# Weight sums for the second MLP spread over the whole first MLP, and its chunk loops written out

## The edit

The 18 units keep their work and their order, but unit t now stands on ScalarE and VectorE in step 4 + 3t (steps 4, 7, ..., 55), on POOL behind `w_ring` of step 6 + 3t, and on SP between the attention loads: `load(i)` comes at every even step, then in every third step the store of unit t and the load of unit t + 2; the first two units are loaded before step 0. `load_xr(0)` stands behind the store of unit 16 (step 52), the stores of x2 one step into the next chunk. The loops over chunks 1 and 2 are written out on TensorE, ScalarE, VectorE and SP.

```diff
 PREP_UNITS = 2 * PAIRS2
-PREP_AT = 3 * STEPS
+PREP_EVERY, PREP_FROM = 3, 3
...
+        def prep_at(s):
+
+            t, rest = divmod(s - PREP_FROM, PREP_EVERY)
+            return t if rest == 0 and 0 <= t < PREP_UNITS else None
...
-            for f in range(W_SLOTS, STEPS):
-                w_ring(0, f)
-            for s in range(STEPS, CHUNKS * STEPS):
+            for s in range(W_SLOTS, CHUNKS * STEPS):
                 w_ring(s // STEPS, s % STEPS)
-                t = s - PREP_AT - W_SLOTS
-                if 0 <= t < PREP_UNITS:
-                    weight_sums(t)
+                if prep_at(s - W_SLOTS) is not None:
+                    weight_sums(prep_at(s - W_SLOTS))
...
-            for i in range(FIRST_UNITS // 2 + 1, HALVES - 2 * per_turn):
-                load(i)
-            store_x2(0)
-            with sp.Fori(1, 3) as c:
-                for i in range(HALVES - 2 * per_turn, HALVES - per_turn):
-                    load(i - per_turn, c)
-                store_x2(c)
+            load(FIRST_UNITS // 2 + 1)
             load_weights(0)
             load_weights(1)
-            for t in range(PREP_UNITS):
-                store_weights(t)
-                if t + 2 < PREP_UNITS:
-                    load_weights(t + 2)
-                if t == 10:
-                    store_x2(3)
-                if t == 12:
+            for s in range(CHUNKS * STEPS):
+                i = s // 2 + FIRST_UNITS // 2 + 2
+                if s % 2 == 0 and i < HALVES:
+                    load(i)
+                t = prep_at(s - 1)
+                if t is not None:
+                    store_weights(t)
+                    if t + 2 < PREP_UNITS:
+                        load_weights(t + 2)
+                if s % STEPS == 1 and s > STEPS:
+                    store_x2(s // STEPS - 1)
+                if s == (CHUNKS - 1) * STEPS + 4:
                     load_xr(0)
...
-            chunk(0, RING_AT)
-            with pe.Fori(1, 3) as c:
-                chunk(c, (c - 1) * CHUNK)
-            for c in range(3, CHUNKS):
+            for c in range(CHUNKS):
                 chunk(c, (start_of(c) + RING_AT) % RING)
...
-                    if isinstance(s, int) and 0 <= s - PREP_AT - 1 < PREP_UNITS:
-                        weights_hi(s - PREP_AT - 1)
+                    if prep_at(s - 1) is not None:
+                        weights_hi(prep_at(s - 1))
...
-            chunk(0)
-            with act.Fori(1, 3) as c:
+            for c in range(CHUNKS):
                 chunk(c)
-            chunk(3)
-            chunk(4)
```

More of the change, by code:

```diff
@@ L506, in load_wc @@
                                  wprep[g % PAIRS2, :, u, :, a:a + w]).then_inc(wc_in[n % WC_SLOTS], 16)
-            per_turn = STEPS // 2
             load_qk(sp, 0)
@@ L1174, in chunk @@
                     split_wo(s, f)
-                    if isinstance(s, int) and 0 <= s - PREP_AT - 1 < PREP_UNITS:
-                        weights_lo(s - PREP_AT - 1)
+                    if prep_at(s - 1) is not None:
+                        weights_lo(prep_at(s - 1))
                     hidden(s, f, w)
@@ L1359, in _ @@
                 mix_lo(early(u))
-            chunk(0)
-            with dve.Fori(1, 3) as c:
+            for c in range(CHUNKS):
                 chunk(c)
-            chunk(3)
-            chunk(4)
             for g in range(ALL_PAIRS):
```

## What the kernel has to compute

```python
scores = (1 / sqrt(64)) * q @ k.T          # 4 batches, 8 heads, 576 tokens, head size 64
mask   = (rel >= 0) & (rel < 64)           # each query sees itself and 63 keys before it
x  = softmax(where(mask, scores, -1e9)) @ v          # -> (2304 tokens, 512)
x2 = (sigmoid(x @ moe_w_gate) * (x @ moe_w_val)) @ moe_w_out      # 512 -> 1536 -> 512
y  = ((x2 @ moe2_w_a) * (x2 @ moe2_w_b)) @ moe2_w_out             # 512 -> 1536 -> 512
```

## Baseline

| | |
|---|---|
| median of three runs | 1028.47 us (1027.4 to 1034.37) |
| profiled execution | 1028.18 us; from its first to its last instruction (span) 1026.4 us |
| busy: PE / PEld / DVE / ACT / POOL | 975.8 / 893.3 / 684.7 / 525.3 / 202.6 us |
| mean granted TensorE clock | 0.982 of full speed |
| DMA moved | 223.38 MB, 218 GB/s |
| share of the chain that ended last: PE / DMA / DVE / ACT / POOL / SP queue / issue | 77 / 7 / 4 / 3 / 3 / 3 / 2 % |

### Its profile

The page is one execution under the profiler, slowest core; times in us unless marked ns, Lnnn a source line. Parts: engine busy times, 40 slices in busy tenths (PEclk is TensorE's granted clock), DMA queues, the critical chain, the costliest instruction groups (busy, mean ns, idle before and its releaser), DMA issues.

```text
span 1026.4 us, 16438 instructions
## 1 busy us (share of the span) xinstructions
PE 975.8 (95%) x5700; PEld 893.3 (87%) x5700; DVE 684.7 (67%) x1496; ACT 525.3 (51%) x1014; POOL 202.6 (20%) x276
## 2 busy tenths in 40 slices
PE   5899999999799999999895899999999999999998
PEld 5799988888678887878685899999999999999998
DVE  5777776666476666887764775685857667664756
ACT  4777777575557575645543334442534434252332
POOL 3022221212021211766655500000000000010000
PEclk9899999999899999999999899999999999999999
DMA  9555544443353444899999948767688676786763
GB/s 215 142 138 146 138 139 126 124 120 109 113 139 95 124 113 124 288 356 329 346 331 367 334 152 335 297 225 266 231 316 289 234 277 224 262 300 233 262 230 118
DMA packets 150542, 223.38 MB, mean 218 GB/s; under 512 B 84928, under 2 KB 104384, under 8 KB 148160
## 3 DMA queue, kind: packets, MB, share of 16 engines
q1 hardware_dynamic: 135104, 171.99, 49.7%
q0 software_dynamic: 15360, 50.34, 15.2%
HBM read 179.83 MB, written 42.47 MB: 217 GB/s over the span
## 4 chain that ended last, share of the span: by engine, by line
PE 77%; DMA 7%; DVE 4%; ACT 3%; POOL 3%; SPq 3%; issue 2%; DVEq 0%; POOLq 0%; ACTq 0%
PE ps L729 12%; PE ps L730 12%; PE ps L731 12%; PE ps L615 10%; PE ps L617 10%; PE ps L616 10%; PE ps L578 3%; DMA p_raw<-in_moe_w_b 3%; PE ps L607 2%; DMA p_raw<-in_moe_w_out 2%; SPq L468 2%; ACT p_out L871 2%; PE ps L588 2%; DVE p_out L1134 2%; DMA out<-ost 1%
## 5 line engine op out<-in xcount | busy, mean ns | idle before, releaser
L615 PE MATMUL ps<-x_hi,gv_hi 128*128 128x384 f32 (+2 forms) x480 | 188.1, 392 | 14.7 <-DVE hid L1117 14.7
L617 PE MATMUL ps<-x_hi,gv_lo 128*128 128x384 f32 (+2 forms) x480 | 180.6, 376 | 0.0
L616 PE MATMUL ps<-x_lo,gv_hi 128*128 128x384 f32 (+2 forms) x480 | 179.9, 375 | 0.0
L729 PE MATMUL ps<-xc,wc 128*128 128x384 f32 x504 | 171.5, 340 | 0.0
L731 PE MATMUL ps<-xc,wc 128*128 128x384 f32 x504 | 170.5, 338 | 0.0
L730 PE MATMUL ps<-xc,wc 128*128 128x384 f32 x504 | 170.4, 338 | 0.0
L238 POOL DMA_DIRECT2D w_raw<-in_moe_w_gate x60 | 46.9, 782 | 358.8 <-DVE wo_lo L1108 344.1
L1204 DVE TENSOR_TENSOR tt<-ps,tt 128x384 f32<-128x384 f32 x108 | 59.4, 556 | 85.4 <-PE ps L731 85.0
L615 PEld LDWEIGHTS ps<-x_hi,gv_hi 128*128 128x128 f32 x480 | 92.7, 193 | 26.1 <-issue 16.2
L617 PEld LDWEIGHTS ps<-x_hi,gv_lo 128*128 128x128 f32 x480 | 92.4, 192 | 12.1
L616 PEld LDWEIGHTS ps<-x_lo,gv_hi 128*128 128x128 f32 x480 | 92.8, 193 | 9.7
(11 more groups left out here) (104 smaller groups left out, 1812.6 us busy)
## 6 DMA issues: line engine op xcount, KB each, us to landing
wc<-wprep SPq DMA_DIRECT2D x54, 1024.0 KB, 6.9
wc<-wprep SPq DMA_DIRECT2D x54, 768.0 KB, 5.7
wprep<-p_out SPq DMA_DIRECT2D x18, 1792.0 KB, 8.0
w_raw<-in_moe_w_gate POOLq DMA_DIRECT2D x60, 256.0 KB, 3.3
w_raw<-in_moe_w_val POOLq DMA_DIRECT2D x60, 256.0 KB, 3.6
w_raw<-in_moe_w_out POOLq DMA_DIRECT2D x60, 256.0 KB, 4.3
v_nat<-in_v SPq DMA_DIRECT2D x64, 128.0 KB, 3.2
k_nat<-in_k SPq DMA_DIRECT2D x40, 128.0 KB, 2.6
```

What stands on the lines that cost most here:

```text
L615: pe.matmul(dst, w_h, m_h, start=first, stop=False)
L616: pe.matmul(dst, w_h, m_l, start=False, stop=False)
L617: return pe.matmul(dst, w_l, m_h, start=False, stop=last)
L729: pe.matmul(dst, w_h, m_h, start=k in (0, 1, 3) and t == 0, stop=False, skip_group_check=True)
```

## On the chip

The kernel now needs 3.0% less time.

The changed kernel takes 998.6 us (median of four runs, 996.8 to 1000.7) against 1028.0 (median of four, 1027.4 to 1034.4); the ratio is 0.9701, 95% interval 0.9658 to 0.9744. The forecast was 996.0 in a range of 988 to 1008. The profiled execution took 1000.73 us, 27.45 less than the one before, and it is the slowest of the four.

A forecast was written before the change was run, and what follows sets the result against it. TensorE was taken to bound the kernel, losing time at the loop's turn and, through the two-buffer chain of units, in chunks 3 and 4. -8.4 - 8.5 - 22.6 + 5.7 + 1.6 = -32.2 from 1028.18 gives 996.0 us, range 988 to 1008.

The forecast's parts named there:

- The turn of the loop: Between steps 23 and 25: writing the loops out removes TensorE's wait for instructions, -8.4 us, bounds 0 and -8.4.
- Chunk 3: Chunk 3 with fewer units runs at TensorE's own pace, 107.5 us instead of 115.97, a gain of 8.5.
- Chunk 4: Chunk 4 with fewer units takes twelve undisturbed steps of 6.24 us, 74.9 instead of 97.52, a gain of 22.6.
- the chain of units: Chunks 3 and 4: two buffers bound 16.55 us each gave a unit every 8.3 us; units three steps apart free this.
- POOL: POOL's four sums, behind the three DMA issues of `w_ring`, fit its sleep in each step: no cost.
- SP's queue: Unit stores and loads between attention loads, and `load_xr(0)` at the end of step 52: no cost; xr up to 6 us.
- The sign that I had named for being wrong: `turn` waiting in chunks 1 and 2 too, or `gv_hi` in chunk 4 waiting for w_raw or xr.
- The rival of a late x: Step 55 waits for `xr` and its VectorE sums hold back `gv_lo` of step 57: up to 6 us, 1002, chance 0.08.
- Chunk 0: Three units in chunk 0 delay `hid` and then `turn`, 1.9 us each, 5.7 in all, bounds 2.4 to 11.
- Chunks 1 and 2: Eight units there, absorbed by VectorE's idle time, cost 0.2 us each, 1.6 in all, bounds 0 to 23.
- The rival of exclusive turns: Each POOL sum stops VectorE on shared ports, 3.3 us per unit, eleven times: 1032, no gain, chance 0.04.
- Slower than before: Rival: the wait before `turn` grows until TensorE's clock falls, 5.5 us for each of eleven units: 1049, chance 0.03.

The follow-up runs named there:

- the loops alone: Kernel before with its loops over chunks 1 and 2 written out, the 18 units staying in steps 37 to 54: 1018.4 us, ratio 0.9917.
- the doubled low part: Changed kernel with VectorE making the low parts of units 0 to 10 twice, the extra result going to unused memory: 1010.6 us.
- the short sums: Changed kernel with POOL's four sums of units 2 to 17 cut to 8 of 256 columns, output not the reference's: 995.2 us, ratio 0.9669.

## Afterwards

### Why the prediction was right, and where it was not

*The turn of the loop*, -8.4: -8.5, in the trace and by the loops alone. The mechanism too, as far as a trace can tell: the "issue" time goes with the turn.

*Chunk 3*, 107.5 forecast: 106.8. The units let go there as forecast.

*Chunk 4*, 74.9 forecast: 82.2. This is the step that failed. It said "So the chain of units lets go. What is late next is TensorE itself". The chain did let go, but I compared only the rate of the units with the steps, not where in its step each unit meets the lists. Two places of three didn't fit: unit 15 directly behind a chunk border, where POOL starts its sums late (4.0 us, shown by moving it and by shortening the sums), and unit 17 in step 55 with the first sums of x. There I had added up VectorE's list and found it "at most one step of 6.24 late at `hid`", harmless; with weights late by DMA and unit 17 in the same step it cost 2.9 us in this trace (1.2 to 3.8 in the others). In the prediction's own terms, two entries of "Nothing" were wrong: that of *POOL*, which "sleeps for most of a step before each `w_ring`" but starts late in step 49, and that of *SP's queue*, which asked when xr would land and not what its load does to the weights beside it. The sign that I had named for being wrong, `gv_hi` in chunk 4 waiting for w_raw, did appear (7.03 us). Three kernels reached 74.9 us, one of them with three units still in chunk 4, so the floor itself was read rightly. The rival of a late x had the right collision and the wrong victim: not xr was waited for but the weights of step 56 beside it.

*Chunk 0*, 1.9 per unit: 1.25, three times 0.65 too much. The mechanism was right, late `hid`, list pushed, `turn` without slack, and it was in steps 5, 8 and 11 as forecast. The size was off since `hid` came 3.5 us late instead of 3.7 (against the sigmoid of the same step in both traces), and the list from `x_lo` to `q_diag` absorbed 0.9 us, not only the 0.62 ahead of `q_diag`; I had left out the small pieces of idle time between.

*Chunks 1 and 2*, 0.2 per unit: 0.0 for eight, and for twelve but for those in a chunk's last step. Each step took 10.35. I read the slack as just used up; the doubled low part shows 1.2 us more.

*POOL beside VectorE.* The rival of exclusive turns is out as a price, but not as behaviour. The tile `gv_lo` in chunks 0 to 2 of the changed kernel, min/median/max ns:

```profile
L1088 DVE TENSOR_TENSOR gv_lo<-w_raw,gv_hi x35: 1218/1220/2248, 49.7 to 387.7; 128x1024 fp32r<-128x1024 f32 x35
```

Ten of these took 1.52 to 2.25 us instead of 1.22, each with one or more of POOL's sums beside it; the longest stood for more than one sum (0.73). With the sums cut to 8 columns only the one beside the whole sums of unit 1 was still long (2.09). This agrees with the Trainium skill ("SBUF — State Buffer", section "SBUF: two separate sides"), by which the loser of the shared ports stands still for a whole instruction. That it costs nothing in chunks 0 to 2 is shown by the short sums; VectorE has idle time behind `gv_lo`. At step 49, where the sums themselves are late, it had a part.

*Slower than before:* no wait before `turn` exceeded 0.98 us, and none in chunks 0 to 3 let the clock fall. It fell at the one wait of 2.82 us, in chunk 4.

The errors in sum: chunk 4 +7.3, chunk 3 -0.7, chunk 0 -2.0, chunks 1 and 2 -1.6, the turn -0.1, the time before step 0 +1.1, second MLP +0.6, together +4.6: 996.0 becomes 1000.6, and the profiled execution took 1000.73. That the total came out 2.6 us from the median of 998.6 is in part luck: terms that I had set too high (4.4 us in all) made up for more than half of the 7.3 that chunk 4 missed, and the profiled execution is 2.1 above the median.

### What to carry to other kernels

When background work is spread through strictly ordered lists, its rate against the step is only half of the account: each piece has a place in the list and a place in the schedule, and the ones at chunk borders and beside the next phase's first work have to be looked at one by one. Work that nobody waits for soon (here the low parts) belongs behind the operation that TensorE waits for, even when this only reorders two neighbours: it was worth 6 us here, a fifth of what the whole change brought, in chunk 0 and at step 49. Single traces of a stretch with late DMAs differ: the same load there lost 1.2 to 3.8 us, so a gain of 1 us wants several traces. And a loop of two turns with a body of twelve steps cost 8.5 us at its one turn.

### What the runs showed of the hardware

The stall at the loop's turn was 2.28 and 2.94 us of "issue" in the trace before; with matmuls at half the full clock from 273.3 to 280.3 us, it made 8.5 us. TensorE in the timeline:

```profile
271.37 0.48 PE L578 MATMUL ps<-k_t,q_diag 128*128 128x128 f32 x2 [2.28 <-issue]
274.79 1.22 PE L578 MATMUL ps<-k_t,q_diag 128*128 128x128 f32 x4 [2.94 <-issue]
```

The Trainium skill ("Runtime: NRT & Kernel Launch", section "Instruction fetch mechanics") says that a taken branch outside the fetched pages stalls the engine. The experiment on the loops alone agrees, though no row shows the fetching itself. The written-out code, longer by twelve steps on three engines, showed no "issue" above 0.66 us at any border of its chunks.

Behind the waits of 0.95 to 0.98 us in chunk 0 the granted clock stayed at its upper level (2.4 GHz); behind the wait of 2.82 us it was at the lower one (1.2 GHz), with matmuls of 384 columns 0.32 us apart instead of 0.17, for about 3 us. Three more kernels have this wait, 2.81 us each, and the clock fell in all three. With the low parts made twice, waits of 1.86 us came three times, and the clock fell behind one of them: the length of the wait alone didn't decide it.

A DMA of POOL's queue that lands in 3.3 to 4.6 us (medians) in chunks 1 and 2 took 10.6 beside a 1792 KB store and a 1536 KB load on SP's queue. The same DMA took 8.6 to 10.6 in all eight kernels that have these two there, and 4.3 and 4.4 in the two whose units end in step 47. The mean DMA share of the chunk was only 0.65 and told nothing of it.
